# One expert-routing and feed-forward kernel: order of the weight splits, of the last group's routing work and of three small operations

## The edit

Step 4 issues the subtraction of weight piece 1 first on VectorE, ahead of the masking of step 5's scores. The casts of pieces 2 to 7 on ScalarE and the subtractions of pieces 2 to 5 on VectorE are each tied to a unit number in two tables. In step 4 ScalarE copies the turned probabilities ahead of step 5's exponentials. VectorE inverts the row sums of step 1 ahead of the masking of step 3. In the last group VectorE's routing parts and weight subtractions sit after other units, and TensorE's small product early_found sits after unit 8 and not 9. Two subtractions of the first expert's weights go behind up_lo(0, 0).

```diff
--- before.py
+++ after.py
@@ -439,7 +439,9 @@
 
             return ps_ring[(UNITS * gr + n) % len(ps_ring)]
 
-        HIGH_AT = {1: 4, 2: 5, 3: 6, 6: 7, 4: 8, 5: 9, 7: 10}
+        HIGH_AT = {1: 4, 2: 5, 3: 6, 4: 7, 6: 8, 5: 9, 7: 10}
+        HIGH_BEHIND = {0: 1, 2: 2, 4: 3, 6: 4, 8: 6, 10: 5, 13: 7}
+        LOW_BEHIND = {3: 2, 6: 3, 8: 4, 12: 5}
 
         def out_of(g):
 
@@ -876,7 +878,7 @@
                 unit(gr, n)
                 if n == 0:
                     early_ranks()
-                if n == 9:
+                if n == 8:
                     early_found()
                 if n == 13:
                     early_gates()
@@ -1014,9 +1016,12 @@
                     x_high(g - 1)
                 for gr, n in ahead:
                     unit(gr, n)
+                if g == FIRST:
+                    turned_probs(g)
                 if g + 1 < STEPS:
                     exps(g + 1)
-                turned_probs(g)
+                if g > FIRST:
+                    turned_probs(g)
                 for gr, n in behind:
                     unit(gr, n)
 
@@ -1030,12 +1035,10 @@
                     at_least(act, h_ab_done, KF * gr + f)
                     act.wait_ge(unit_done, UNITS * gr + n + 1)
                     act.copy(h_a[:], ring_of(gr, n)[:, 0:GT]).then_inc(h_a_done, 1)
-                    if gr == 0 and f + 1 < KF:
-                        weights_high(f + 1)
                     if f >= 1:
                         hidden_hi(gr, f - 1)
-                if gr == 0 and n in (8, 13):
-                    weights_high(KF + (n == 13))
+                if gr == 0 and n in HIGH_BEHIND:
+                    weights_high(HIGH_BEHIND[n])
                 if n == UPS:
                     hidden_hi(gr, KF - 1)
                 if n >= UPS:
@@ -1225,6 +1228,8 @@
                 ahead, behind = ffn_of(g)
                 if g > FIRST:
                     x_low(g - 1)
+                else:
+                    weights_low(1)
                 if g + 1 < STEPS:
                     mask_max(g + 1)
                 for gr, n in ahead:
@@ -1246,8 +1251,6 @@
 
             def unit(gr, n):
                 f = n // 3
-                if gr == 0 and n < UPS and n % 3 == 0 and 0 < f + 1 < KF:
-                    weights_low(f + 1)
                 if n < UPS and n % 3 == 1:
                     dve.wait_ge(h_a_done, KF * gr + f + 1)
                     dve.wait_ge(unit_done, UNITS * gr + n + 1)
@@ -1259,6 +1262,8 @@
                     dve.tensor_tensor(h_m[f % 2][:], h_m[f % 2][:], ring_of(gr, n)[:, 0:GT], ALU.max).then_inc(h_done, 1)
                     if f >= 1:
                         hidden_lo(gr, f - 1)
+                if gr == 0 and n in LOW_BEHIND:
+                    weights_low(LOW_BEHIND[n])
                 if n == UPS:
                     hidden_lo(gr, KF - 1)
                 if n == UPS and gr == 0:
@@ -1464,8 +1469,8 @@
             mask_scores(2)
             place_keys(3)
             row_max(2)
+            invert(1)
             mask_max(3)
-            invert(1)
             invert(2)
             place_keys(4)
             place_keys(5)
@@ -1492,24 +1497,24 @@
                 unit(GROUPS - 1, n)
                 if n == 1:
                     early_star()
-                if n == 5:
+                if n == 3:
                     early_rows()
-                if n == 8:
+                if n == 6:
                     early_places()
+                if n == 9:
+                    early_index()
                 if n == 10:
                     early_gate_parts()
-                if n == 12:
-                    early_index()
-                if n in (13, 15, 16, 17):
-                    first_expert_lo((13, 15, 16, 17).index(n))
+                if n in (12, 15):
+                    first_expert_lo((12, 15).index(n))
                 if n == UPS:
                     early_slot_gates()
-                    first_expert_lo(4)
+                    first_expert_lo(2)
+                    first_expert_lo(3)
                 if n > UPS:
-                    first_expert_lo(4 + n - UPS)
+                    first_expert_lo(3 + n - UPS)
             rows_lo(0)
             keep(0)
-            first_expert_lo(7)
 
             TE = [P, NT, NE]
             TP = [P, NT, 2, NB]
@@ -1542,6 +1547,8 @@
             dve.tensor_tensor(onehot[:, 0:NT, :], picked[:], over(left[:], TE, 2), ALU.mult
                               ).then_inc(onehot_done, 1)
             up_lo(0, 0)
+            first_expert_lo(6)
+            first_expert_lo(7)
             up_lo(0, 1)
 
             dve.wait_ge(lexp_done, 1)
```

## What the kernel has to compute

```python
# attention, for 2 x 8 heads, 768 positions, 64 wide
k_sum = k.reshape(B, H, nb, 32, D).max(axis=3)
v_sum = v.reshape(B, H, nb, 32, D).mean(axis=3)
scores_l = where(abs(pos_i - pos_j) < 16, scale * q @ k.T, -1e9)
scores_s = scale * q @ k_sum.T + log(32)
a = softmax(concat([scores_l, scores_s]))
x = (a @ concat([v, v_sum])).reshape(1536, 512)
# dense layer: w1, w2, w3 are 512 x 768, w_out is 768 x 512
x = max(x @ w1, x @ w2, x @ w3) @ w_out
# experts: rows with x @ w_skip > 0 go to expert argmax(x @ w_gate)
y = gate * (relu(x @ w1[e]) @ w2[e])      # w1[e] 512 x 1024, w2[e] 1024 x 512
out = x + y   # for the chosen rows, x for the others
```

## Baseline

| | before |
|---|---|
| median of 3 runs | 463.56 us (463.21 to 464.97) |
| the profiled execution's own time, its span | 464.07 us, 462.2 us |
| TensorE matmul busy (PE) | 438.3 us, 95% |
| VectorE (DVE), ScalarE (ACT), GpSimd (POOL) busy | 222.0, 175.4, 74.7 us |
| PE busy, 12 to 60 us | 42.25 of 48 us |
| PE busy, 60 to 250 us | 189.86 of 190 us |
| PE busy, 250 to 300 us | 48.27 of 50 us |
| PE busy, 300 to 420 us | 119.89 of 120 us |
| granted TensorE clock | 0.993 over the whole, 1.00 from 24 to 420 us |
| one 128x1536 weight subtraction on VectorE | 1.76 us median of 5, longest 2.99 |

### Its profile

One profiled execution on the slowest core, in us unless ns is written; L12 is line 12 of the kernel. 1 busy time (PEld: TensorE's weight loads), 2 busy tenths in 40 slices (PEclk: granted clock), 3 DMA queues, 4 the chain that ended last, 5 costly groups with the idle time before them and its releaser, 6 DMA issues. The chain is left out here.

```text
span 462.2 us, 10572 instructions
## 1 busy us (share of the span) xinstructions
PE 438.3 (95%) x3578; PEld 389.9 (84%) x3579; DVE 222.0 (48%) x554; ACT 175.4 (38%) x470; POOL 74.7 (16%) x81
## 2 busy tenths in 40 slices
PE   1889899999999999999999999999999999999994
PEld 1578799999999999999999898888878878877873
DVE  4887853564345244344224674853222222275662
ACT  4776734334433333323322443222222222353641
POOL 0311452320001010000000100211111111111111
PEclk9899999999999999999999999999999999999998
DMA  7999312621310031030015512391101011116400
GB/s 259 360 327 350 103 47 74 216 95 29 119 32 28 30 121 31 29 109 1 1 47 210 202 59 80 99 346 57 45 24 44 23 45 45 40 45 227 179 0 3
DMA packets 22484, 48.35 MB, mean 105 GB/s; under 512 B 3901, under 2 KB 8765, under 8 KB 22449
## 3 DMA queue, kind: packets, MB, share of 16 engines
q1 hardware_dynamic: 20048, 41.62, 26.1%
q0 software_dynamic: 2400, 6.24, 4.1%
HBM read 39.51 MB, written 9.96 MB: 107 GB/s over the span
## 5 line engine op out<-in xcount | busy, mean ns | idle before, releaser
L737 PE MATMUL bank<-x_hi,w_hi 128*128 128x256 f32 x432 | 125.5, 290 | 3.7 <-DVE w_lo L1221 3.3
L737 PE MATMUL bank<-x_lo,w_hi 128*128 128x256 f32 x432 | 121.9, 282 | 0.0
L737 PE MATMUL bank<-x_hi,w_lo 128*128 128x256 f32 x432 | 121.8, 282 | 0.0
L737 PEld LDWEIGHTS bank<-x_hi,w_hi 128*128 128x128 f32 x432 | 81.7, 189 | 6.7 <-DVE w_lo L1221 4.0
L737 PEld LDWEIGHTS bank<-x_hi,w_lo 128*128 128x128 f32 x432 | 81.7, 189 | 0.0
L737 PEld LDWEIGHTS bank<-x_lo,w_hi 128*128 128x128 f32 x432 | 81.5, 189 | 0.0
L1698 POOL TENSOR_TENSOR probs<-probs,rowinv 128x480 f32<-128x480 f32 x24 | 23.9, 1000 | 179.0 <-DVE rowinv L1206 179.0
L1426 DVE TENSOR_TENSOR u_lo<-bank,u_hi 128x512 fp32r<-128x512 f32 x28 | 19.3, 691 | 65.2 <-ACT u_hi L1060 65.2
L1739 POOL DMA_INDIRECT rows<-x_rows,index_next x16 | 17.7, 1109 | 175.4 <-DVE index_next L1431 120.0
L1064 ACT ACTIVATE up<-bank 128x512 f32<-128x512 f32 x28 | 16.8, 598 | 72.8 <-PE bank L835 56.1
L1032 ACT COPY h_a<-bank 128x256 f32<-128x256 f32 x36 | 13.4, 373 | 78.5 <-PE bank L737 78.5
(11 more groups left out here) (239 smaller groups left out, 795.1 us busy)
## 6 DMA issues: line engine op xcount, KB each, us to landing
e_raw<-experts_dram SPq DMA_DIRECT2D x24, 512.0 KB, 7.5
v_w<-v_dram SPq DMA_DIRECT2D x24, 192.0 KB, 2.9
w_raw<-ffn_w_dram SPq DMA_DIRECT2D x5, 768.0 KB, 11.1
k_all<-k_all_dram SPq DMA_DIRECT2D x8, 400.0 KB, 4.4
q_t<-q_dram SPq DMA_DIRECT2D x24, 128.0 KB, 4.2
x_rows<-y_rows SPq DMA_DIRECT2D x12, 256.0 KB, 2.8
out_dram<-y_rows SPq DMA_DIRECT2D x12, 256.0 KB, 3.1
v_nat<-v_nat_dram SPq DMA_DIRECT2D x3, 512.0 KB, 6.4
```

Of the source, the lines that this page charges most:

```text
L737: mm = pe.matmul(ring_of(gr, n)[:, 0:GT], w_parts[a][:, f, (w * KD + k) * P:(w * KD + k + 1) * P], x_parts[c][:, gr % XS, k, :], start=i = ...
```

## Forecast, written ahead of the run

TensorE bounds the kernel, busy 438.3 of 462.2 us. Gains 0.75 + 0.67 + 1.62 + 1.0 + 0.7 = 4.7 us, less about 0.3 for new waits: 463.56 - 4.4 = 459.2 us, range 458.2 to 461.0.

## Measured

The kernel now needs 1.2% less time.

| | before | after |
|---|---|---|
| median of 4 runs each | 463.84 us (463.21 to 464.97) | 458.54 us (457.81 to 459.68) |
| ratio after / before | | 0.9881, 95% interval 0.9869 to 0.9892 |
| span of the profiled execution | 462.2 us | 456.6 us |
| TensorE matmul busy | 438.3 us | 436.7 us |

What follows compares the result with a forecast made beforehand.

Steps and rivals of the forecast that it cites:

- A wait of TensorE reaches the end whole: A wait removed before or between TensorE's busy stretches (60 to 250, 300 to 420 us) should reach the end almost whole.
- Piece 1: 0.75 us: Group 0, TensorE's 1.01 us wait for weight piece 1's low part: TensorE resumes about 0.75 us earlier.
- Pieces 3 and 4: 0.67 and 1.62 us: Group 0, waits for low parts of weight pieces 3 and 4: both go, with over a microsecond of slack.
- The 0.3 us allowed for new waits: Taken off the summed gain of 4.7 us: about 0.3 us for new small waits.
- The last group: 1.0 and 0.7 us: Last group: the 1.0 us wait for the places and the 0.7 us wait for the hidden rows' low part go.
- The moved inversion: nothing: Second turn of probabilities: its 1.83 us wait goes, but the next TensorE work needs late value means; counted as nothing.
- The turned probabilities ahead: nothing: Copying the turned probabilities first, ahead of the exponentials, is worth nothing, since no wait hangs on it.
- The prediction's own way to no gain: Piece 1 blocks VectorE before step 5's masking; piece 2, keys, next turn wait 1 us each: 462.5 us; "same" 0.10.

## Looking back

### Why the prediction was right, and where its steps were not

The prediction, 459.2 us with a range of 458.2 to 461.0, held: 458.54 us was measured, 5.3 us less than before, where 4.4 had been forecast. The terms of its sum came nearly as reasoned; what was measured beyond them is a term that it had put at nothing, the moved inversion, and the range was just wide enough to hold it. A part of the nearness is the starting point: the sum began at 463.56 us, and the kernel before took 463.84 in the end. The main cause of the gain is that TensorE all but stops waiting for the low parts of the first group's weights: 3.30 us of such waits before, 0.33 us and a new one of 0.17 after, and with that part of the change alone the kernel took 460.96 us against 463.85, 2.9 us of the 5.3. The second is the last group's routing: with that part alone it took 461.94 us against 463.85, 1.9 us. The third is the moved inversion: alone 462.70 us against 463.85. These three add up to 6.0 us and the whole brought 5.3; in ratios that is 0.0128 (about 0.003 either way) against 0.0119, so they agree within their intervals.

- **A wait of TensorE reaches the end whole.** Right. TensorE was busy for all but 0.14 us from 60 to 250 us and all but 0.11 us from 300 to 420 us, and what went in the traces (about 4.5 us of waits, and 1.0 us of the stretch ahead of the dense layer's first unit) makes up all but 0.1 us of the 5.6 by which the span fell.
- **Piece 1: 0.75 us.** Right. Its wait fell from 1.01 to 0.33 us, 0.68 less. Its cast on ScalarE is the bound: VectorE idles 0.48 us for it and then subtracts in 1.76 us.
- **Pieces 3 and 4: 0.67 and 1.62 us.** Right. They are ready at 41.5 and 44.8 us, ahead of TensorE. The 0.3 us allowed for new waits was 0.17 us, for a maximum on VectorE that holds a PSUM bank while it reads it. The maximum is no later than it was (it starts 12.8 us after the first unit in both kernels); TensorE is there 0.7 us sooner, since it waits less for piece 1.
- **The last group: 1.0 and 0.7 us.** Right, and none of it came back in the expert's weights, which are split later now.
- **The moved inversion: nothing.** This step failed. The prediction saw that TensorE would only change its wait for the turned step into one for the value means, and that is so (1.83 us became 2.14). It stopped at this next wait of TensorE, and didn't follow what the inversion releases on another engine. GpSimd's product for step 1 now runs at 14.9 us, in VectorE's idle time, and not at 17.5 us beside VectorE's maximum of keys, which took 1.30 us beside it and 0.55 without. VectorE's low part of x comes 0.8 to 0.9 us sooner, and the first unit starts 1.0 us sooner. With the inversion moved but the product held back to its old time, the maximum took 1.34 us again, x came no sooner, and the kernel took 463.56 us against 463.96, where the move alone had given 462.70 against 463.85. The intervals of these two runs overlap, so the trace shows the collision, and that it is the whole of the gain is not shown.
- **The turned probabilities ahead: nothing, "since no wait hangs on it".** This step failed too, and it left the sum right by luck, since the copy was in the change. No wait hung on it in the old schedule; in the new one, piece 1's subtraction makes step 5's exponentials 2.2 us later, counted from the first unit (4.3 us behind it before, 6.6 after), and the copy behind them would come after TensorE wants it. With the copy put back behind them TensorE waited 1.88 us for it and the kernel took 461.33 us. So the small gain of doing piece 1 first (0.68 us) is only to be had with this copy moved. The prediction's own way to no gain named exponentials some 2 us late, which is what came, but not this copy as what would wait for them; piece 2's cast, which it named too, came no later (8.1 us behind the first unit in both).

The clock alone is not the reason for the inversion's gain. It looked like one: before, the granted clock of TensorE fell to 0.50 (1.2 GHz; 0.68 in the mean from 18 to 20 us, 0.50 from 20 to 22), after the wait of 1.83 us, and sixteen small products took 1.12 us there; after, it stayed at 1.00 (2.4 GHz) and they took 0.69. But with throwaway products in that wait the clock stayed at 1.00 as well, the first unit started no sooner and the kernel took 463.61 us, as much as the kernel before takes in executions of such a clock (463.59). The time saved by faster products was spent waiting for VectorE. The other way round, three of ten executions of the kernel with the inversion alone ran at a lower mean clock (0.994), and they took 464.34 us in the median, no less than the kernel before in its own executions of such a clock (464.23). So the gain seems to need both engines on time, VectorE by the moved product and TensorE by its clock; of the second half these three executions are all the evidence.

### What to carry to other kernels

When a move turns one wait into another, don't stop at the next wait of that engine: list what else the moved operation releases, and on which engine and beside what that now runs. An operation that "nothing waits for" is only free in the schedule that was profiled; if another part of the same change delays its neighbours, recount its slack there. Where two engines reach a point nearly together, speeding up one gains nothing, and only a run that speeds up one alone shows that.

### What the runs showed of the hardware

Durations stretched by a neighbour do not show as idle time. VectorE's 128x384 maximum of two SBUF operands took 0.55 us in the median of 20, 1.30 us when GpSimd's product ran at its start (before), and 1.96 us in the changed kernel at 46.65 us, beside a GpSimd subtraction of 4.53 us. In the kernel before, the product had begun 0.1 us ahead and two of them took 2.24 us; the maximum ended at 18.9 us, about 0.4 us after the first product's end at its usual 0.99 us. In the changed kernel GpSimd's subtraction ran from 43.67 to 48.20 us and the maximum ended at 48.61 us, again 0.4 us after it. The Trainium skill, "SBUF — State Buffer", section "SBUF: two separate sides", says that a VectorE instruction with two SBUF inputs and a GpSimd instruction that reads SBUF take turns on a shared port pair, and that whoever comes second is blocked for the whole of the other's instruction. By that rule the maximum's work would begin at about 18.5 us, when the product is over, and end near 19.0; it ended at 18.9, so the trace agrees.

The fall of TensorE's clock differs between executions with the same instructions around it. In the two profiled runs of unchanged code before the first unit, one kept 1.00 throughout (the first group's part alone) and one fell later than the kernel before did (the last group's part alone). Their rows from 20 to 24 us (PEclk is the third number from the right):

```profile
20.00:22.00 2.00, 1.98 (x45) 1.48 (x41) 1.90 (x6) 1.95 (x5) 0.99 (x1) 1.00 1.02 412
```

```profile
20.00:22.00 2.00, 1.98 (x27) 1.33 (x22) 1.90 (x6) 1.80 (x5) 0.99 (x1) 0.58 1.00 401
22.00:24.00 2.00, 2.00 (x24) 1.61 (x21) 1.97 (x5) 0.68 (x2) 0.00 (x0) 0.56 1.06 432
```

From the second score product to the first unit these took 16.51 and 17.17 us, and the kernel before, whose clock fell from about 18.5 us on, 16.57. A fall can thus cost next to nothing, where another engine is the limit, or about 0.6 us when it comes a little later. It can also cost more: with step 4's copy put back behind the exponentials, a clock of 0.53 to 0.62 from 36 to 40 us, behind a wait of 1.88 us, let 24 products of the dense layer take 4.48 us in place of 2.97.
